# Reading the moving operand of every layer matmul from its last token to its first

**Trace summary.** The page is one execution under the profiler, slowest core; times in us unless marked ns, Lnnn a source line. Parts: engine busy times, 40 slices in busy tenths (PEclk is TensorE's granted clock), DMA queues, the critical chain, the costliest instruction groups (busy, mean ns, idle before and its releaser), DMA issues.

```text
span 2196.6 us, 27816 instructions
## 1 busy us (share of the span) xinstructions
PE 2180.8 (99%) x9653; PEld 1816.4 (83%) x9653; DVE 1420.3 (65%) x2143; ACT 1312.7 (60%) x2202; POOL 318.3 (14%) x471
## 2 busy tenths in 40 slices
PE   9999999999999999999999999999999999999999
PEld 8788888888878888888888888888888888888887
DVE  5676666666766656666556777767776665566654
ACT  5676666666765565555557656666676555555554
POOL 0432121221660000000044000000067000000000
PEclk9999999999999999999999999999999999999999
DMA  9101212111120010110211101101112001011000
GB/s 310 39 19 58 67 39 67 52 64 62 42 64 27 12 38 1 38 38 1 62 39 53 38 1 38 38 1 38 57 39 67 27 12 38 1 38 38 1 20 19
DMA packets 56795, 93.58 MB, mean 43 GB/s; under 512 B 4432, under 2 KB 40528, under 8 KB 56656
## 3 DMA queue, kind: packets, MB, share of 16 engines
q1 hardware_dynamic: 56656, 91.82, 12.6%
HBM read 67.14 MB, written 24.66 MB: 42 GB/s over the span
## 4 chain that ended last, share of the span: by engine, by line
PE 97%; DMA 1%; POOL 1%; ACT 1%; DVE 1%; issue 0%; SPq 0%; ACTq 0%; DVEq 0%
PE ring L340 50%; PE acc L340 41%; PE acc L522 2%; PE ring L522 2%; PE ring L587 1%; DMA raw<-x_kept 1%; PE acc L546 0%; PE acc L587 0%; POOL w L482 0%; DMA qk_raw<-k 0%; ACT out_sb L959 0%; POOL wo L490 0%; DVE work L1182 0%; DVE stmp L1147 0%; ACT w L804 0%
## 5 line engine op out<-in xcount | busy, mean ns | idle before, releaser
L340 PE MATMUL ring<-xp,w 128*128 128x502 f32 x5040 | 1278.0, 388 | 3.4 <-DVE work L1182 3.2
L340 PEld LDWEIGHTS ring<-xp,w 128*128 128x128 f32 x5040 | 948.3, 188 | 196.0 <-DVE work L1182 4.9
L340 PE MATMUL acc<-gp,wo 128*128 128x502 f32 x4032 | 1054.0, 391 | 0.8 <-DVE gp L1233 0.3
L340 PEld LDWEIGHTS acc<-gp,wo 128*128 128x128 f32 x4032 | 758.8, 188 | 155.4 <-DVE gp L1228 1.3
L1182 DVE TENSOR_TENSOR work<-ring,work 128x502 f32<-128x502 f32 x240 | 163.3, 681 | 257.7 <-PE ring L340 257.4
L937 ACT ACTIVATE gp<-work 128x502 fp32r<-128x502 f32 x144 | 90.2, 626 | 327.9 <-DVE work L1208 327.9
L1174 DVE TENSOR_TENSOR ring<-ring,work 128x502 f32<-128x502 f32 x240 | 165.3, 689 | 171.9 <-PE ring L340 170.5
L1228 DVE TENSOR_TENSOR gp<-work,gp 128x502 fp32r<-128x502 f32 x240 | 168.2, 701 | 101.6 <-ACT gp L937 92.1
L1233 DVE TENSOR_TENSOR gp<-work,gp 128x502 fp32r<-128x502 f32 x240 | 165.4, 689 | 103.5 <-ACT gp L945 103.5
L868 ACT ACTIVATE work<-ring 128x502 f32<-128x502 f32 x240 | 141.4, 589 | 114.4 <-PE ring L340 112.4
L862 ACT ACTIVATE ring<-ring 128x502 f32<-128x502 f32 x240 | 138.0, 575 | 19.8 <-PE ring L340 1.1
(11 more groups left out here) (100 smaller groups left out, 1598.2 us busy)
## 6 DMA issues: line engine op xcount, KB each, us to landing
raw<-v_t SPq DMA_DIRECT2D x24, 502.0 KB, 5.1
x_kept<-out_sb SPq DMA_DIRECT2D x24, 502.0 KB, 3.0
raw<-x_kept SPq DMA_DIRECT2D x24, 502.0 KB, 5.1
out_t<-out_sb SPq DMA_DIRECT2D x22, 502.0 KB, 3.3
wo_raw<-w_out SPq DMA_DIRECT2D x28, 256.0 KB, 3.0
qk_raw<-q SPq DMA_DIRECT2D x24, 256.0 KB, 2.7
qk_raw<-k SPq DMA_DIRECT2D x24, 256.0 KB, 3.0
qk_raw<-q SPq DMA_DIRECT2D x15, 384.0 KB, 3.9
```

The lines of the kernel that those rows point to most:

```text
L340: ins = nc.tensor.matmul(out, w[c][a], x[c][d], start=first and n == 0, stop=last and n == len(terms) - 1, skip_group_check=True)
```

**Timings so far.**

- median of 3 executions: 2197.2 us (2196.45 to 2203.01)
- the profiled execution: span 2196.6 us, 27816 instructions
- PE (TensorE matmul) busy: 2180.8 us, 99%, 9653 instructions
- PEld (TensorE weight load) busy: 1816.4 us, 83%
- DVE (VectorE) busy: 1420.3 us, 65%
- ACT (ScalarE) busy: 1312.7 us, 60%
- POOL (GpSimd) busy: 318.3 us, 14%
- DMA: 93.58 MB, mean 43 GB/s

**Reference program.**

```python
def _attn_ref(q, k, v, tau):                       # B, N, C = 2, 6016, 256
    qn = q / (np.linalg.norm(q, axis=1, keepdims=True) + 1e-06)
    kn = k / (np.linalg.norm(k, axis=1, keepdims=True) + 1e-06)
    s = kn.transpose(0, 2, 1) @ qn / tau           # C x C scores
    s = s - s.max(-1, keepdims=True)
    a = np.exp(s)
    a /= a.sum(-1, keepdims=True) + 1e-09
    return v @ a

def _moe_ref(x, w_in, w_out):                      # 12032 tokens, 256 -> 2048 -> 256
    h = x @ w_in
    return (h - np.tanh(h)) @ w_out

def _moe2_ref(x, w_gate, w_val, w_out):            # 12032 tokens, 256 -> 1536 -> 256
    gate = 1.0 / (1.0 + np.exp(-(x @ w_gate)))
    return (gate * (x @ w_val)) @ w_out

# reference: _moe2_ref(_moe_ref(_attn_ref(q, k, v, tau)))
```

**Change tried.** Every matmul that `products` issues reads its moving operand with a step of -1 along the tokens. The up products read x backwards, so the PSUM tiles, the work tiles and `gp` hold a block's tokens in reverse order; the down products read `gp` backwards, so that `acc` has the tokens in their usual order again. The addresses read and written, the tiles, the number of instructions and all semaphores are as before.

```diff
             terms = [(c, a, d) for c in range(len(w)) for a, d in ((HI, HI), (LO, HI), (HI, LO))]
             for n, (c, a, d) in enumerate(terms):
-                ins = nc.tensor.matmul(out, w[c][a], x[c][d], start=first and n == 0,
+                ins = nc.tensor.matmul(out, w[c][a], x[c][d][:, ::-1], start=first and n == 0,
                                        stop=last and n == len(terms) - 1, skip_group_check=True)
             return ins
```

**Outcome.** Run time went up by 1.4%.

The changed kernel takes 2230.05 us (2229.66 to 2231.96, 3 executions), before 2197.2 us: ratio 1.0144, 95% interval 1.013 to 1.0158, slower by 33 us. All of it lies in TensorE's own time: the span of the profiled execution grew by 32.6 us, PE's busy time by 33.6 us, and the other engines' hardly moved.

The account below looks back on a forecast made before the run. The prediction took TensorE to bound the kernel throughout, almost wholly in its matmuls. Its terms summed as 2197.2 + 0 - 0 = 2197 us; it forecast 2198 us, range 2190 to 2260.

Parts of the forecast that it names:

- the forecast of no change: Whole kernel: the backward read leaves the time at about 2198 us; chance 0.66 of landing within 0.3%.
- the zero term of its sum: Moving-operand fetch of each matmul: reading backward takes the same 224 ns as forward, so 0 us is added.
- neighbours remain neighbours: Moving-operand read: going backwards, every element is still adjacent to the one before, so the fetch should stay at 224 ns.
- Bound and multiplier: TensorE bounds the kernel throughout; a change in one matmul's time counts 5040 + 4032 = 9072 times and reaches the end undiminished.
- Order inside a tile: Buffers between engines: they are handed over as whole tiles, so the order inside one frees nothing earlier.
- The strongest way to the other side: Moving-operand reader: step -1 breaks ascending pairs, 209 ns more per matmul, 1896 us, so 4093 us; chance of slower overall 0.27.
- milder form: Moving-operand reader: 10 ns more at each matmul's start from the row's end, giving 2288 us; no chance of its own.
- The rule on lines: SBUF reads: consecutive accesses to one 16-byte line run at full bandwidth; four fp32 share a line in either direction.

**Why the prediction was right in its range and wrong in its likeliest case.**

The kernel became slower by 33 us, 2197.2 to 2230.05 us. The range of 2190 to 2260 us holds that; the forecast of no change, 2198 us with a chance of 0.66, does not. The range did so by luck: no term of the prediction leads to 2260 us, and its only two costs for a backward read, 4093 and 2288 us, lie outside.

**The main cause.** TensorE's matmuls follow each other more slowly when they read the moving operand from the top of the row downward: from one matmul's start to the next's it took 229.8 ns on average instead of 226.2 ns. 3.6 ns x 9072 matmuls is 33 us. It is the order of the pairs along the row that costs, not the order of the tokens in a pair: with pairs of tokens read from last to first, but each pair forward, the kernel took 2231.4 us; with the pairs read forward and the two tokens of each exchanged, 2199.2 us, ratio 0.9998 to the kernel before.

**The step that failed** is "I expect the fetch to be symmetric, at 224 ns", the zero term of its sum, which rested on "neighbours remain neighbours". In the fully reversed row every token's neighbour is still the one before it, and yet each matmul took 3.6 ns more; only inside a pair was turning the order free. The prediction read its pace from one group of matmuls, nine in 2.02 us, and took it as a single figure. The starts of all 9072 show distances from 220 to 234 ns when reading upward, 36% of them at 224 or less. Reading downward gave none under 228 ns. A look at this spread would have shown that forward reads of equal length don't keep one pace, so that the quick ones had something to lose. It would not have told which change loses it.

**Bound and multiplier.** The prediction said that TensorE bounds the kernel, and that a change in one matmul is multiplied by 9072 and reaches the end undiminished. This was right. The up products lost 4.61 ns in each of 5040 and the down products 2.37 ns in each of 4032, together 32.8 us of the 32.85 measured. TensorE's idle time at these matmuls didn't grow (2.7 us after, 4.2 before), the granted clock, the share of full speed that TensorE's throttle let through, stayed at the 2.4 GHz level (0.998 before, 0.996 after), and float32 matmuls that the change doesn't touch kept their median of 379 ns.

**Order inside a tile.** That it frees nothing earlier was right too: TensorE's idle time at these matmuls fell by 1.5 us and no more. The other engines kept their busy times (VectorE 1420.3 and 1421.9 us), and only waited longer for TensorE.

**The strongest way to the other side** had the right place, the moving-operand reader, and the wrong mechanism and size. It let a step of -1 break ascending pairs and double each matmul, for 4093 us. But pairs broken in just this way, while the pairs themselves went up, cost nothing, and pairs left whole but taken downward cost everything; the price is 3.6 ns and not 209. Its milder form put 10 ns on the start at the row's end, for 2288 us. What the runs have on the start speaks against it as the main thing, without closing the case. With rows moved so that a backward read begins on a multiple of 64 bytes, the kernel took 2247.7 us, no better but worse. When the second and third matmul of each product's three read 496 tokens, reading both downward cost 23.1 us against the same kernel reading upward, while starting in the middle of the row and making a single jump down cost 7.7 us. So about two thirds of the loss appear only with the many steps down, and up to a third may belong to where the read begins. That the steps themselves cost is the likeliest reading, but it isn't shown: the all-downward read also begins higher in the row than any upward one that was tried. Nor does the loss lie beside the downward matmuls alone: of the 7.8 ns that each product's three matmuls lost there, 2.0 ns came between the start of the first, upward in both kernels, and that of the second.

**The rule on lines.** The prediction named the Trainium skill (SBUF — State Buffer, section "Door 1"), by which consecutive accesses to one 16-byte line run at full bandwidth, and added that four values share a line in either direction. The rule speaks of hits in a line and says nothing of the order of the lines; the free exchange inside a pair (2199.2 us) agrees with it, and the cost of going down from pair to pair (2231.4 us) isn't covered by it. No run separates the two pairs of one line from the lines themselves. That direction is free was the prediction's own inference.

**What stays open.** Why a downward walk is slower was not measured: whether the reader prepares the next higher piece, or the walk collides with the weight load beside it. With half the weight columns in two of three matmuls the loss from reading backward was 19 us instead of 33, in one execution each: the backward distance fell from 229.8 to 229.3 ns and the forward one rose from 226.2 to 226.8 ns. So the weight load may have a part, and most of the loss remains with less of it. Whether more than two tokens (8 bytes) may be turned at no cost was not tried.

**What to carry to other kernels.**

Where matmuls run back to back, keep the moving operand's address going up. In this kernel a reversal inside pairs of float32 values was free, and one from pair to pair cost 1.5%. Before calling an address change free, look at the spread of the start-to-start distances of the matmuls and not at one run of them: distances that differ between equal shapes say that something other than the shape sets the pace. Here moving the rows by 40 bytes changed them, so that addresses had a part. A few nanoseconds per matmul are tens of microseconds when 9072 of them are the critical path.

**What the runs showed of the hardware that was not expected.**

- Equal float32r matmuls of 502 columns, all read upward, started 220 to 234 ns apart, and the distance went with the matmul's place in the quad. The second matmul of a quad's sixth up product was at 220 ns in 236 of 240 cases, the first of the seventh, in the first layer, at 226 or 227 in 94 of 96. 502 columns at 2.4 GHz are 209 ns.
- Moving the rows by 40 bytes in their slots made the forward distances nearly uniform, 81% at 225 to 227 ns, with the mean at 227.3 ns and the kernel 0.36% slower; the quick ones fell from 36% to 1%. With backward reading the same move raised the mean from 229.8 to 231.7 ns.
- Loading half the weight columns shortened a load from 189 to 136 ns and didn't speed up the matmuls (2206.85 us, one execution).
- Streaming 496 columns instead of 502 in 6048 matmuls gained 0.24%, where the columns alone stand for 0.69% (6048 x 2.5 ns = 15 us). The distance after the second matmul of each product's three stayed at 225.1 ns; only that after the third fell, from 226.0 to 224.0 ns.
